# Key and query products moved to VectorE, and the first increments ahead of the first up projection

## The diff under test

VectorE's helpers `keys` and `queries` are called for every unit from `prep_end`, and GpSimd's `prep` is gone; GpSimd keeps its weight splits. On TensorE the two increments of units 0 and 1 take the place of the filler matmuls ahead of the first up projection, and on VectorE the two states made from them go ahead of the split of weight slice 5. SyncE's loads of units 3 and 4 get waits on the queries and on the gates' last column, of units 0 and 1.

```diff
                 unit_left(0)
+                sp.wait_ge(q_done, 1)
+                sp.wait_ge(by_done, 1)
                 load_unit(3)
                 load_w(RAW + 3)
                 unit_left(1)
+                sp.wait_ge(q_done, 2)
+                sp.wait_ge(by_done, 2)
                 load_unit(4)
...
-            def prep(u, s):
-                j = u % RING
-                q, k = qkf_sb[0:ROWS, j, 0], qkf_sb[0:ROWS, j, 1]
-                if s == 1:
-                    pool.wait_ge(qk_in[j], 16 * (u // RING + 1))
-                    pool.wait_ge(dec_done, u + 1)
-                    pool.tensor_tensor(k, k, dec[0:ROWS, u % 2], ALU.mult).then_inc(k_done, 1)
-                if s == 3:
-                    pool.wait_ge(inv_done, u + 1)
-                    pool.tensor_tensor(q, q, inv[0:ROWS, j], ALU.mult).then_inc(q_done, 1)
...
-            for g in LAYER0:
-                for slot in SLOTS:
-                    if g.index == 0:
-                        for m in first_splits(slot):
-                            split_w(m)
-                    for u, s in prep_at(g, slot):
-                        prep(u, s)
+            for slot in SLOTS:
+                for m in first_splits(slot):
+                    split_w(m)
...
             result_whole(1)
-            keep_warm(1)
+            increment_whole(0)
+            increment_whole(1)
             up(LAYER0[0], 0)
             up(LAYER0[0], 1)
-            increment_whole(0)
-            increment_whole(1)
...
             def prep_end(u, s):
                 if s == 1:
                     scan(u, PAIRS - 1).then_inc(dec_done, 1)
+                    if FIRST <= u:
+                        keys(u)
                 if s == 3:
...
                         nc.vector.tensor_copy(by[0:ROWS, batch(u)], f[:, :, P - 1]).then_inc(by_done, 1)
+                    if FIRST <= u:
+                        queries(u)
...
-                dve.wait_ge(qk_in[j], 16)
+                dve.wait_ge(qk_in[j], 16 * (u // RING + 1))
...
             main(1, 3)
+            main(0, 2)
+            main(1, 2)
             split_w(5)
             gated(LAYER0[0], 0)
-            main(0, 2)
             split_lo(LAYER0[0], 0)
-            main(1, 2)
             flag, hint = first_run(dve, body)
```

## What the kernel has to compute

```python
f = 1.0 / (1.0 + np.exp(-f_logit))
for t in range(S):
    state = f[:, :, t, :, None] * state + np.einsum('bhd,bhe->bhde', k[:, :, t], v[:, :, t])
    y[:, :, t] = np.einsum('bhd,bhde->bhe', q[:, :, t], state)
x = y.transpose(0, 2, 1, 3).reshape(B * S, H * D)          # 3072 x 384
h = x @ w_in                                               # 384 x 2048
x = (np.maximum(h, 0.0) + np.log1p(np.exp(-np.abs(h)))) @ w_out
h = x @ w_in2
return np.where(h >= 1, h, np.where(h <= -1, 0.0, (h + 1) ** 2 / 4)) @ w_out2
```

## Baseline

| | |
|---|---|
| time, median of 3 runs | 889.06 us |
| profiled execution, its own time | 889.23 us |
| its span | 887.5 us |
| TensorE matmuls busy | 870.9 us (98%) |
| VectorE busy | 535.9 us (60%) |
| ScalarE busy | 455.7 us (51%) |
| GpSimd busy | 73.6 us (8%), 63 instructions |
| TensorE's longest waits by releaser | 4.1 us in 6 waits on VectorE's gate (L1139), 3.8 us in one at the start on GpSimd's constants, 2.0 us in 3 on VectorE's totals (L1335) |
| GpSimd's five weight splits (L634) | from 13.39 us, 9.72 us |
| VectorE's second low part of x (L1356) | from 17.91 us, 0.56 us |
| TensorE's filler matmuls ahead of the first up projection (L719) | from 17.28 us, 1.12 us |
| first matmul of the first up projection (L654) | 18.61 us |

### One profiled run, no edit

The page is one execution under the profiler, slowest core; times in us unless marked ns, Lnnn a source line. Parts: engine busy times, 40 slices in busy tenths (PEclk is TensorE's granted clock), DMA queues, the critical chain, the costliest instruction groups (busy, mean ns, idle before and its releaser), DMA issues.

```text
span 887.5 us, 16937 instructions
## 1 busy us (share of the span) xinstructions
PE 870.9 (98%) x6640; PEld 725.8 (82%) x6640; DVE 535.9 (60%) x978; ACT 455.7 (51%) x884; POOL 73.6 (8%) x63
## 2 busy tenths in 40 slices
PE   7899999999999999999999999999999999999998
PEld 4798888888888888888888888888888888888886
DVE  6989977766666775644455555554555454554544
ACT  6877666657667656655677432333232332323222
POOL 5212211111111111100000100000000000000000
PEclk9999999999999999999999999999999999999999
DMA  8622331112212111500232200200200200200001
GB/s 309 236 89 81 102 112 58 51 40 99 86 53 99 51 51 40 193 1 1 89 97 64 72 1 0 72 1 1 71 1 1 72 1 0 72 1 1 37 0 37
DMA packets 23455, 54.18 MB, mean 61 GB/s; under 512 B 2384, under 2 KB 3920, under 8 KB 23376
## 3 DMA queue, kind: packets, MB, share of 16 engines
q1 hardware_dynamic: 23376, 53.09, 17.8%
HBM read 43.65 MB, written 9.44 MB: 60 GB/s over the span
## 4 chain that ended last, share of the span: by engine, by line
PE 90%; DVE 5%; issue 2%; ACT 1%; DMA 0%; POOL 0%; DVEq 0%; SPq 0%; ACTq 0%; POOLq 0%
PE h_ps L654 15%; PE y_ps L654 14%; PE y_ps L655 14%; PE h_ps L655 14%; PE y_ps L656 14%; PE h_ps L656 14%; PE att_ps L813 1%; PE att_ps L821 1%; PE att_ps L784 1%; PE att_ps L799 1%; DVE dec L1226 1%; PE att_ps L726 1%; DVE g_lo L1191 1%; DVE gate L1139 1%; DVE qkf_sb L1206 0%
## 5 line engine op out<-in xcount | busy, mean ns | idle before, releaser
L1191 DVE TENSOR_TENSOR g_lo<-gate,g_hi 128x512 fp32r<-128x512 f32 (+1 forms) x207 | 135.6, 655 | 304.0 <-ACT g_hi L971 303.3
L654 PE MATMUL h_ps<-x_hi,w_hi 128*128 128x512 f32 (+1 forms) x624 | 238.0, 381 | 4.4 <-DVE gate L1139 4.1
L654 PE MATMUL y_ps<-g_hi,w_hi 128*128 128x512 f32 (+1 forms) x627 | 233.4, 372 | 1.0 <-DVE y_sb L1197 1.0
L655 PE MATMUL y_ps<-g_lo,w_hi 128*128 128x512 f32 (+1 forms) x627 | 233.1, 372 | 0.0
L656 PE MATMUL y_ps<-g_hi,w_lo 128*128 128x512 f32 (+1 forms) x627 | 233.0, 372 | 0.0
L655 PE MATMUL h_ps<-x_lo,w_hi 128*128 128x512 f32 (+1 forms) x624 | 232.6, 373 | 0.0
L656 PE MATMUL h_ps<-x_hi,w_lo 128*128 128x512 f32 (+1 forms) x624 | 232.6, 373 | 0.0
L933 ACT ACTIVATE soft<-h_ps 128x512 f32<-128x512 f32 x95 | 56.8, 598 | 262.9 <-PE h_ps L656 261.8
L654 PEld LDWEIGHTS h_ps<-x_hi,w_hi 128*128 128x128 f32 x624 | 117.3, 188 | 29.2 <-issue 6.4
L654 PEld LDWEIGHTS y_ps<-g_hi,w_hi 128*128 128x128 f32 x627 | 118.1, 188 | 22.0 <-DVE y_sb L1197 1.2
L656 PEld LDWEIGHTS y_ps<-g_hi,w_lo 128*128 128x128 f32 x627 | 118.1, 188 | 20.5
(11 more groups left out here) (112 smaller groups left out, 584.4 us busy)
## 6 DMA issues: line engine op xcount, KB each, us to landing
qkf_sb<-qkf SPq DMA_DIRECT2D x24, 512.0 KB, 4.2
w_raw<-w SPq DMA_DIRECT2D x32, 384.0 KB, 5.6
v_sb<-v SPq DMA_DIRECT2D x24, 304.0 KB, 4.9
qkf_sb<-qkf SPq DMA_DIRECT2D x24, 256.0 KB, 4.2
qkf_sb<-x_mid SPq DMA_DIRECT2D x6, 768.0 KB, 5.6
out<-y_sb SPq DMA_DIRECT2D x16, 256.0 KB, 2.3
x_mid<-y_sb SPq DMA_DIRECT2D x15, 256.0 KB, 2.5
x_mid<-y_sb SPq DMA_DIRECT2D x6, 128.0 KB, 1.8
```

The costliest lines, as they stand in the source:

```text
L654: nc.tensor.matmul(out_ap, hi1, hi2, start=start, stop=False, skip_group_check=True)
L655: nc.tensor.matmul(out_ap, hi1, lo2, start=False, stop=False, skip_group_check=True)
L1191: nc.vector.tensor_tensor(g_lo[:, t % 2, g.columns(t)], gate[:, t % 2, 0:g.n], g_hi[:, t % 2, g.columns(t)].bitcast(F32), ALU.subtract).th ...
```

## Forecast, written ahead of the run

The prediction took VectorE and TensorE, both close to their limit in the groups of 256 tokens, to bound the kernel. 889.06 us, less 0.4 for the start, plus 1.0 for later gates and totals, gave about 889.7 us; range 887.0 to 893.2 us.

## Measured

New time over old: 1.0046, so close to no change.

The kernel takes 893.16 us (median of 6 runs, 892.43 to 893.86) against 889.12 us before: a ratio of 1.0046, 95% interval 1.0036 to 1.0055, that is 4.0 us slower. A sixth run of the kernel before took 1239.16 us and stands outside the ratio. The runs of the change lie in two clusters, 892.4 to 892.6 us at a mean granted TensorE clock of 0.998 to 0.999, and 893.7 to 893.9 us at 0.996 to 0.997; the profiled execution is of the second (893.7 us, span 892.0 us).

A forecast was written before the change was run, and what follows sets the result against it.

The forecast's parts named there:

- Where it acts: From 111 us on (units 10 to 23) VectorE's added work costs nothing; the earlier groups of 256 tokens decide.
- The start: Start of the kernel: first gate perhaps 0.3 us later, second about 0.4 us earlier; 0.4 us taken off the time.
- The disturbance by GpSimd: Units 2 to 9: each product on GpSimd cost VectorE 0.3 to 0.4 us, 5 to 6 us together.
- its term of 1 us for later gates: Groups of 256 tokens: VectorE's added load beyond its idle time delays gates and totals, and TensorE waits about 1 us.
- The strongest way to a slower time: GpSimd disturbs only weight splits; VectorE gets about 9 us more against 8 us idle: near 893 us; slower, chance 0.32.
- The condition for the faster time: GpSimd's disturbance of VectorE is as large as a whole product: near 887 us; faster by over 0.2%, chance 0.24.

## Afterwards

### Why the prediction was wrong

The prediction was about 889.7 us, 0.6 us more than before and "no change that counts", with a range of 887.0 to 893.2 us; a time slower by over 0.2% had a chance of 0.32. The kernel took 893.16 us, 4.0 us more than before: at the very edge of the range, and 3.5 us off the sum.

**The main cause.** VectorE makes each key or query product (0.68 us) directly ahead of the next slot's gate (its part of the activation), for which TensorE waits; GpSimd had made it beside that gate and the work behind it. With the same products moved behind the gate and nothing else changed, the kernel took 888.36 us instead of 893.16 us. From 22 us on, TensorE waited 4.1 us for gates before the change, 7.3 us with it, and again 4.1 us with the products behind the gate.

**Where it acts: right.** The prediction said that from 111 us on, with groups of 512 tokens, VectorE's added work costs nothing, and that the groups of 256 tokens decide. With the change the gates are 4.81 us late at 129 us and still 4.81 us at 493 us.

**The start: right in kind.** The term was 0.4 us off the time, the first gate perhaps 0.3 us later and the second about 0.4 us earlier. The first came 0.15 us earlier and the second 0.61 us. With the new start alone, and the products still on GpSimd, the kernel took 888.60 us, 0.57 us less than the kernel beside it (the interval of the ratio, 0.9984 to 1.0003, includes 1, though every run lies below the lowest of the kernel before). In the profiled execution its gates are 0.26 us early at 124 us; the last store, which landed in 2.4 us instead of 2.7 us, makes up the rest.

**The disturbance by GpSimd: right in kind, too small.** The prediction took 0.3 to 0.4 us of VectorE's time for each GpSimd product. Between the kernel with the new start alone (products on GpSimd) and the one with the products on VectorE behind the gate it was 0.63 us in the stretch up to 111 us, almost the product's own 0.68 us: VectorE's busy time from 22 to 111 us rose by 0.81 us only, for 10.2 us of new instructions. The prediction's sum, with 0.63 us in it, would have left VectorE hardly any net load, and its term of 1 us for later gates nearly nothing. So this error brought the forecast nearer to the measured time, which is luck.

The Trainium skill, "SBUF — State Buffer", section "SBUF: two separate sides", says that a VectorE instruction with two SBUF inputs and a GpSimd instruction that reads SBUF exclude each other: the one that starts first runs through, and the other is blocked until then. The traces agree: with the new start alone, a weight split that began 0.09 us after a GpSimd product ended 0.82 us after that product's end, and took 2.02 us where it takes 0.95 us alone; a gate, with one of its inputs in PSUM, took its usual 0.42 us beside such a product.

**The step that failed** is "Part of it fits into its idle time; the rest, about 1 us, appears as later gates and totals". It weighed the added work against VectorE's idle time as if the place did not matter. The price of a place ahead of a gate is paid by TensorE; the relief from GpSimd comes in the weight splits behind the gate, for which TensorE hardly waits (0.2 us once before the change), and it gives little back: the gate behind the first such split came 0.67 us early with the change, and the next gate behind a product was 0.96 us late. With the products alone, TensorE waited 4.2 us more on gates and totals between 22 and 125 us, and the kernel took 892.82 us, 3.65 us more than the kernel before beside it; the term should have been 3.65 us and not 1 us. The kernel's program had said it: in VectorE's loop `prep_end` comes last in a slot of these groups, and the next slot begins with `gated`.

**The strongest way to a slower time** named about 893 us, the time that came, for a reason that was not the one: it supposed that GpSimd's products do not disturb VectorE, so that the amount of work would be 9 us more. The amount grew by less than 1 us. That the number fits is luck. The condition for the faster time, near 887 us, was a disturbance as large as a whole product; it was nearly met (0.63 for 0.68 us), and the kernel still came out slower. With the products behind the gate the kernel took 888.36 us.

**The clock, not foreseen.** In part of the runs, TensorE also ran at half its clock for a few microseconds, which the kernel before did not show. The last section has it; it cost 1.28 us in the profiled execution.

The sum for the profiled execution, 893.7 against 889.2 us: 0.6 us won by the second gate; from there to 125 us 4.1 us more of TensorE's waits (10.3 for 6.2 us); 1.3 us for the half clock. Together these are the 4.8 us by which the gates are late from 129 to 493 us. The last store gives 0.3 us back. In the medians the parts do not add up so well: the start alone (0.57 us less) and the products alone (3.65 us more) make 3.1 us of the 4.0 us. The median of the change lies between its two clusters; the lower one, at about 892.5 us, is 3.4 us above the kernel before.

### What to carry to other kernels

Before work is moved to an engine that executes in order, look at the instruction that will stand behind it and at who waits for that one: 44 products of 0.68 us cost 4.8 us more ahead of an awaited result than behind it here (the half clock of part of the runs counted in), all of it in the stretch where TensorE waits for that result. Busy shares can't tell these two apart (VectorE is busy 547.0 us in the one and 544.4 us in the other, 61% in both); the wait column of the timeline can. When two engines hold each other up, work taken from one may cost the other almost nothing in sum, and still cost the kernel, if the delay moves from a place with slack to one without.

### What the runs showed of the hardware that had not been expected

Weight splits on VectorE, with both inputs in SBUF, did not run side by side with GpSimd's products: two splits that began beside one took 2.02 and 1.68 us and ended 0.82 and 0.83 us after it, where a split alone takes 0.95 us. In the first 111 us each GpSimd product had cost VectorE 0.63 us, nearly as long as the product takes on VectorE. A gate, with one input in PSUM, took its usual 0.42 us.

TensorE's clock fell once in the profiled execution of the change. The windows view of the stretch:

```profile
36.70:40.10 3.40, 3.40 (x16) 3.40 (x17) 2.86 (x6) 2.95 (x8) 0.00 (x0) 0.50 0.29 82
```

The granted clock was 0.50, 1.2 instead of 2.4 GHz, for 3.4 us, and 16 matmuls ran in it where 37 ran in the same stretch with the new start alone. Just before it, TensorE had waited 1.86 and 2.00 us for gates. With the products alone, where these two waits were 1.68 and 2.00 us, the profiled execution kept 1.00. Whether the two waits set off the fall was not tested on its own.

The price can be read from these two executions. From the end of the 2.00 us wait to the next wait for a gate, TensorE made the same 144 matmuls without a gap; first the change, then the products alone:

```profile
36.67:50.62 13.95, 13.95 (x144) 13.10 (x144) 11.37 (x23) 10.90 (x25) 0.00 (x0) 0.88 0.15 44
```

```profile
36.96:49.63 12.67, 12.66 (x144) 11.64 (x144) 11.37 (x23) 10.90 (x25) 0.00 (x0) 1.00 0.17 51
```

The fall cost 1.28 us, and the two clusters of runs, 892.5 and 893.7 us, lie 1.2 us apart. A clock of 0.50 for 3.4 of 892 us lowers the mean by 0.002, which is about how far the two clusters lie apart (0.998 to 0.999 against 0.996 to 0.997). That the unprofiled runs of the upper cluster hold the same fall is concluded from this and not seen.
